# Two neighbouring buffers of a two-layer MoE kernel change places: split x and gathered rows

**Profile.** One profiled execution on the slowest core, in us unless ns is written; L12 is line 12 of the kernel. 1 busy time (PEld: TensorE's weight loads), 2 busy tenths in 40 slices (PEclk: granted clock), 3 DMA queues, 4 the chain that ended last, 5 costly groups with the idle time before them and its releaser, 6 DMA issues.

```text
span 1216.9 us, 27945 instructions
## 1 busy us (share of the span) xinstructions
PE 1188.4 (98%) x9835; PEld 1150.1 (95%) x9835; DVE 965.0 (79%) x1563; ACT 815.9 (67%) x1479; POOL 415.1 (34%) x423
## 2 busy tenths in 40 slices
PE   8998989999999999999999999999999999999997
PEld 8983589999999999999999999999999999999996
DVE  6988778889777777789877789987777777788885
ACT  5994567878666666656666656566666666677874
POOL 4464113323221212122312153443434444345431
PEclk9999999999999999999999999999999999999999
DMA  8999968889667666679677676656666666678780
GB/s 305 373 336 362 137 197 277 264 272 282 232 214 240 217 222 226 218 178 258 214 226 224 210 213 220 203 188 216 220 217 221 227 225 216 212 251 287 259 269 17
DMA packets 194770, 284.35 MB, mean 234 GB/s; under 512 B 39350, under 2 KB 154898, under 8 KB 194674
## 3 DMA queue, kind: packets, MB, share of 16 engines
q1 hardware_dynamic: 181986, 249.99, 65.4%
q0 software_dynamic: 12384, 33.10, 7.7%
q10 hardware_dynamic: 304, 0.01, 0.0%
HBM read 250.48 MB, written 33.49 MB: 233 GB/s over the span
## 4 chain that ended last, share of the span: by engine, by line
PE 86%; DVE 8%; issue 3%; ACT 2%; DMA 1%; ACTq 0%; POOL 0%; DVEq 0%; POOLq 0%
PE back L1807 38%; PE bank L1786 33%; PE bank L1778 3%; PE bank L1755 3%; PE back L1616 2%; PE bank L1592 2%; PE bank L1780 1%; DVE w2l L507 1%; DVE w1l L499 1%; PE bank L1666 1%; DMA lb<-in_lower_bound 1%; DVE gx L523 1%; DVE hl L916 1%; ACT w1h L1352 1%; PE back L1690 1%
## 5 line engine op out<-in xcount | busy, mean ns | idle before, releaser
L1786 PE MATMUL bank<-xs,w1h 128*128 128x256 f32 x2496 | 463.3, 284 | 2.4 <-DVE h_sum L909 1.6
L1807 PE MATMUL back<-w2h,hh 128*128 128x264 f32 (+1 forms) x1376 | 392.8, 285 | 0.4 <-DVE hl L916 0.4
L1807 PE MATMUL back<-w2l,hh 128*128 128x264 f32 (+1 forms) x1376 | 389.8, 283 | 0.0
L1807 PE MATMUL back<-w2h,hl 128*128 128x264 f32 (+1 forms) x1376 | 388.5, 282 | 0.0
L1786 PEld LDWEIGHTS bank<-xs,w1h 128*128 128x128 f32 x2496 | 382.0, 189 | 5.3 <-issue 1.5
L1509 ACT ACTIVATE hh<-bank 128x512 fp32r<-128x512 f32 x312 | 186.5, 598 | 277.2 <-PE bank L1786 275.3
L1786 PE MATMUL bank<-xs,w1l 128*128 128x256 f32 x1248 | 348.9, 280 | 0.0
L916 DVE SCALAR_TENSOR_TENSOR hl<-bank,hh 128x512 fp32r<-128x512 f32 x312 | 215.5, 691 | 114.0 <-ACT hh L1509 111.6
L499 DVE TENSOR_TENSOR w1l<-w1raw,w1h 128x1024 fp32r<-128x1024 f32 x188 | 230.3, 1225 | 45.8 <-ACT w1h L1352 45.0
L1807 PEld LDWEIGHTS back<-w2h,hh 128*128 128x128 f32 x1376 | 259.4, 189 | 0.6 <-DVE hl L916 0.6
L1807 PEld LDWEIGHTS back<-w2l,hh 128*128 128x128 f32 x1376 | 259.8, 189 | 0.0
(11 more groups left out here) (223 smaller groups left out, 1188.4 us busy)
## 6 DMA issues: line engine op xcount, KB each, us to landing
w1raw<-in_moe_w SPq DMA_DIRECT2D x94, 1024.0 KB
w2raw<-in_moe_w SPq DMA_DIRECT2D x94, 1024.0 KB, 5.8
rows_b<-yb SPq DMA_DIRECT2D x86, 128.0 KB, 2.6
xin<-in_x SPq DMA_DIRECT2D x19, 512.0 KB, 5.5
fin<-in_f_logit SPq DMA_DIRECT2D x19, 512.0 KB, 7.3
rows_a<-h_rows SPq DMA_DIRECT2D x12, 516.0 KB, 4.4
w_stage<-in_moe_w SPq DMA_DIRECT2D x12, 512.0 KB, 7.7
rows_a<-held SPq DMA_DIRECT2D x7, 516.0 KB, 6.6
```

The lines of the kernel that those rows point to most:

```text
L1786: ins = mm(bank[j % UB][:, f * GW:(f + 1) * GW], w[p][:, o:o + P], xs[:, p, a, c * GW:(c + 1) * GW], start=k == 0, stop=k == 3 * DC - 1)
L1807: ins = mm(bank[Y_BANK + rows_slot(i, t)][:, 0:n], a[:, j, o:o + P], w[p][:, 2 * j + f, 0:n], start=(j, f, k) == (0, 0, 0), stop=(j, f, k) ...
```

**Timings so far.**

| | us |
|---|---|
| runs before | 1217.1, 1218.64, 1218.74; median 1218.64 |
| profiled execution, its own time | 1218.6 |
| its span | 1216.9 |
| PE busy | 1188.4 (98%) |
| DVE busy | 965.0 (79%) |
| ACT busy | 815.9 (67%) |
| POOL busy | 415.1 (34%) |
| mean granted TensorE clock | 0.995 |

**Computes.**

```python
# x, f_logit: (2, 5056, 256)
f = lower_bound + (1.0 - lower_bound) * sigmoid(f_logit)
for t in range(S):
    h = f[:, t] * h + (1.0 - f[:, t]) * x[:, t]
    y[:, t] = h
x = y.reshape(10112, 256)
# layer 1: logits = normalized x @ normalized expert_emb.T / tau; layer 2: logits = x @ w_gate
# in each layer, with e the expert of the largest logit and gate_w its softmax weight:
for e in range(8):
    h = np.maximum(x[mask] @ w1[e], 0.0)          # 256 -> 1024
    out[mask] = gate_w[mask, None] * (h @ w2[e])  # 1024 -> 256
```

**Modification.** The declaration of xs is put ahead of that of xb. No other line changes. The two take 12320 bytes in either order, so buffers behind them keep their places.

```diff
         meta = sb("meta", [P, 2 * ST], fp32)
 
+        xs = sb("xs", [P, 2, 2, DC * GW], f32r)
         xb = sb("xb", [P, 2 * G, D + 2], fp32)
-        xs = sb("xs", [P, 2, 2, DC * GW], f32r)
         row_i = sb("row_i", [P, 2 * G], i32)
```

**Estimate beforehand.** The prediction took TensorE to bound the kernel from 200 to 1190 us. With no instruction, byte or wait changed and xs no dearer to access, its terms summed to zero on the path: 1218.3 us, between 1213 and 1222.

**Effect.** New time over old: 1.006, so slower.

The kernel after takes 1225.4 us, median of 5 runs (1224.56 to 1228.46), against 1218.11 us (1216.67 to 1218.74, 5 runs). The ratio is 1.006, 95% interval 1.0048 to 1.0072: slower by 0.6%, some 7 us. The profiled execution took 1225.4 us, its span 1223.7 us, 6.8 us more than before, at the same mean granted clock, 0.995.

The account below looks back on a forecast made before the run.

Parts of the forecast that it names:

- What bounds the kernel: From 200 to 1190 us TensorE is busy nearly all the time, at clock 0.99 to 1.00; VectorE and ScalarE have slack.
- Time can only come from reads and writes of xs that cost more at the odd start: Only accesses to xs at its old place, 32 bytes past a multiple of 2048, could change time; sum zero on the path.
- The comparison behind it: Steady stretch, 602.00 to 604.52 us: up matmuls 0.460 ns per column, down matmuls 0.465, so reading xs is no dearer.
- The comparison of halves of xs: In the up matmuls, the c=1 half crossed a multiple of 2048, c=0 did not; both triples take 0.35 us.
- Writes of xs at the same pace: 128x512 writes into xs take 601 ns on ScalarE, 691 on VectorE; into hh and hl 598 and 691: no gain.
- The gathers into xb don't matter: The gather into xb starts at a multiple of 2048 in either order, so it adds nothing.
- The way to slower that the prediction named: xs in step with one parity's w1h and w1l; 3744 up matmuls each 1.5 ns longer, 5.6 us; slower chance 0.13.
- the rival: Weight and moving-data reads meet in the up matmuls, giving 1224 us; chance of slower by over 0.2% was 0.13.

**Why the prediction was wrong.**

The cause of the 7 us: each up matmul reads xs while TensorE loads a weight block of w1 beside it, and since the change both start at the same remainder modulo 512 bytes (a distance of 0, where it was 32). The start of one up matmul to that of the next takes 119.37 ns in place of 117.09, 3744 times, 8.5 us (8.4 us with the few long gaps counted in); the matmuls lie on the path that sets the end, and the gaps of all other matmuls shrank by 1.6 us together, which leaves the 6.8 us of the span. Two kernels show that it is the distance, not a place: with w1 alone moved so that the distance is 32 again, and xs still at a multiple of 512, the time was 1218.2 us and the pace 116.99 ns; with w1 and xs moved by 32 together, a distance of 0 and xs at its old remainder, it was 1223.73 us and 119.00 ns. Why the pace depends on this distance, and whether the two reads really get in each other's way, the runs don't show; nor do they tell 512 from 128 or 256, since the only distances run (0, 32, 64 and 480) stay apart in these counts too.

- **What bounds the kernel: right.** The prediction said that TensorE is busy nearly all of 200 to 1190 us and that ScalarE and VectorE have slack. The profile after has 6.4 of the 6.8 us of span in PE's busy time, and no group of VectorE or ScalarE changed by more than a microsecond of work.
- **"Time can only come from reads and writes of xs that cost more at the odd start": this step failed.** It took the odd start as the one that could cost, and so put the sum at nothing once it saw no cost there. The even start was the dear one, by 2.3 ns for each of 3744 up matmuls. Nor is "even" a property of xs alone: counted in the partition itself, xs starts 160 bytes past a multiple of 2048 before and 128 after, and at an odd start, 32 past a multiple of 512 in the count from the first buffer, it was slow as well once w1 was moved along with it (119.00 ns). The comparison behind it (up matmuls at 0.460 ns per column, down matmuls at 0.465) was read rightly but answers another question: it says that xs was no dearer than w2 at the old distance, and nothing of the new one. It also set one mean against another. The down matmuls of layer 2, 256 columns wide too, average 118.6 ns in the kernel before, but sorted by the block of w2 that they read they run from 116.5 to 123.4 ns: a spread three times the 2.3 ns that the change cost.
- **The comparison of halves of xs failed to see it for the same reason.** It set the half of xs that ran over a multiple of 2048 against the one that did not, and found 0.35 us for three matmuls of either. The two halves start 1024 bytes apart, so both lay at a distance of 32 from a weight block, as every up matmul of the kernel before did; the comparison could not tell of another distance. The down matmuls did hold others: blocks of w2 start 1056 bytes apart, which takes them through all 16 distances from 0 to 480 against the blocks of hh and hl. But they would have given no warning: those at a distance of 0 took 118.6 and 118.1 ns in layer 2, those at 32 took 123.4 and 119.2 (the first value where the weights are a block of hh, the second where they are one of hl). The distance that sorts the kernels by their up matmuls thus does not sort the down matmuls.
- **Writes of xs at the same pace: right.** ScalarE's 128x512 write took 601 ns before and 600 after, VectorE's 691 both times.
- **The gathers into xb don't matter: right.** With 32 unused bytes ahead of both, xs and xb still in the new order, the kernel took 1219.04 us, ratio 1.0009 (0.9999 to 1.0019); with xb at its old place and 480 unused bytes ahead of xs it took 1226.28 us.
- **The way to slower that the prediction named was close to the one that came:** weight reads and moving reads that start in step. It tied the step to a multiple of 2048 and so to the weights of one parity (one of the two sets of buffers that pairs use in turn), and sized it at 1.5 ns for each up matmul, 5.6 us; both parities showed it alike (119.35 and 119.39 ns), at 2.3 ns, 8.5 us, of which 1.6 were regained elsewhere. The error was in its weight: slower by over 0.2% had a chance of 0.13, and the upper bound of the range, 1222 us, left out the rival's own 1224 us. As no up matmul of the kernel before had the new distance, the rival could not be counted that unlikely, and a range that held it was due.

The Trainium skill, page "TensorE: Matmul & The Clock Gate", section "Back-to-back issue gap", states that in a stream of weight loads and matmuls the spacing of matmuls is set by both operations. This case's traces agree: moving only the stationary buffer, w1, by 448 bytes took the spacing from 118.08 to 116.99 ns. The same section's formula for an isolated gap, N/2.4 + 2.5, gives an estimate of 109.2 ns for 256 columns; the up matmuls of these traces, each with a weight load beside it, lie 117.0 to 119.4 ns apart at a granted clock of 0.99 to 1.00.

**What to carry to other kernels.**

When a kernel is bound by TensorE with a weight load for every matmul, the place of the moving operand against the stationary one can be a parameter of it: here 32 bytes of distance moved 3744 matmuls by 2% each and the kernel by 0.6%. A change of placement should be judged by distances between operands that are read at the same time, and before a row is taken as evidence that a start is harmless, ask whether that trace holds any instruction with the new distance. Where it holds none, the even place isn't the safe guess, and a pad of 32 bytes is a cheap test. It is a test and no rule: the down matmuls of this kernel don't follow the distance.

**What the runs showed of the hardware.**

- The pace of this kernel's up matmuls (128x256 float32r, a 128x128 weight load beside each) depends on the distance of the two operands in the partition; by that distance modulo 512 bytes it was 119.0 to 119.4 ns at 0, 117.0 to 117.1 at 32, 117.8 at 64, 118.1 at 480. If 512 is the right count, the difference between 32 and 480 shows that the direction matters and not only the size. Distances of 96 to 448 bytes were not tried.
- The same distance does not order the down matmuls. Those of layer 2 (256 columns, kernel before) start 116.5 to 123.4 ns apart by the block of w2 that they read, 118.6 and 118.1 at a distance of 0, 123.4 and 119.2 at 32. What sets their pace was not tested.
- The slow pace is mostly one value: at a distance of 0 the gap is 120 or 121 ns for 50 to 60% of the matmuls, at 32 or 480 for 15 to 17%, and at 64 for 3%. At 480 the mean is nevertheless 1 ns above that at 32.
- The durations of load and matmul grow together from a distance of 32 to 0: medians of 188 ns for both loads and 280 for the matmul before, 190 to 192 and 283 after.
- The 256 up matmuls of single tiles that use w1h (L1778) went from 117.5 to 120.1 ns apart as well (gaps over 160 ns left out, which here leaves 46 of them), but their group kept a busy time of 63.9 us and a mean of 327 ns, since most of them wait for other work.
